# Expert layers: token rows loaded as 32-token blocks and transposed by VectorE instead of TensorE

**Trace summary.** The page is one execution under the profiler, slowest core; times in us unless marked ns, Lnnn a source line. Parts: engine busy times, 40 slices in busy tenths (PEclk is TensorE's granted clock), DMA queues, the critical chain, the costliest instruction groups (busy, mean ns, idle before and its releaser), DMA issues.

```text
span 1653.5 us, 29910 instructions
## 1 busy us (share of the span) xinstructions
PE 1583.4 (96%) x10182; PEld 1406.4 (85%) x10183; DVE 854.6 (52%) x2113; ACT 714.4 (43%) x1008; POOL 188.8 (11%) x155
## 2 busy tenths in 40 slices
PE   7999999999999499999999999996999999999996
PEld 7999999999999388888888888884888888888885
DVE  5657656566576264655556565543424444234421
ACT  4666566565675142442434343322324344233321
POOL 0001011011010410110111111102101111011100
PEclk9999999999999699999999999997999999999998
DMA  5213132223132312223033322312313314313110
GB/s 184 65 44 95 43 93 76 61 74 92 43 95 93 137 59 113 74 102 146 29 141 136 146 83 87 141 39 78 147 43 141 140 42 152 132 40 145 45 34 32
DMA packets 82044, 151.34 MB, mean 92 GB/s; under 512 B 47068, under 2 KB 47196, under 8 KB 73824
## 3 DMA queue, kind: packets, MB, share of 16 engines
q1 hardware_dynamic: 62832, 59.00, 12.3%
q10 hardware_dynamic: 8064, 58.72, 8.9%
q0 software_dynamic: 11120, 33.24, 5.2%
HBM read 117.70 MB, written 37.24 MB: 94 GB/s over the span
## 4 chain that ended last, share of the span: by engine, by line
PE 91%; DVE 3%; DMA 1%; issue 1%; ACT 1%; POOL 1%; SPq 0%; POOLq 0%; DVEq 0%; ACTq 0%
PE ps L1118 9%; PE ps L1100 9%; PE ps L1102 9%; PE ps L1101 9%; PE ps L1120 9%; PE ps L1119 9%; PE ps L976 7%; PE ps L963 7%; PE ps L1108 4%; PE ps L951 4%; PE ps L1075 2%; PE ps L939 2%; PE ps L941 2%; PE ps L940 2%; PE ps L1087 2%; PE ps L994 2%
## 5 line engine op out<-in xcount | busy, mean ns | idle before, releaser
L581 ACT ACTIVATE h_sb<-ps 128x512 f32<-128x512 f32 x160 | 95.6, 598 | 509.3 <-PE ps L1102 509.3
L1118 PE MATMUL ps<-w_hi,hT_hi 128*128 128x512 f32 x640 | 263.8, 412 | 0.0
L1100 PE MATMUL ps<-w_hi,xT_hi 128*128 128x512 f32 x640 | 258.4, 404 | 3.0 <-DVE xT_lo L860 3.0
L1102 PE MATMUL ps<-w_hi,xT_lo 128*128 128x512 f32 x640 | 252.0, 394 | 0.0
L1101 PE MATMUL ps<-w_lo,xT_hi 128*128 128x512 f32 x640 | 251.2, 393 | 0.0
L1120 PE MATMUL ps<-w_hi,hT_lo 128*128 128x512 f32 x640 | 250.3, 391 | 0.0
L1119 PE MATMUL ps<-w_lo,hT_hi 128*128 128x512 f32 x640 | 249.8, 390 | 0.0
L867 DVE TENSOR_TENSOR hT_lo<-ps,hT_hi 128x512 fp32r<-128x512 f32 x160 | 110.4, 690 | 249.7 <-ACT hT_hi L586 249.7
L758 DVE TENSOR_TENSOR w_lo<-raw,w_hi (+1 forms) x64 | 146.7, 2293 | 31.5 <-ACT w_hi L485 19.6
L963 PE MATMUL ps<-vv,k_feat 128*128 128x65 f32 x1280 | 150.5, 273 | 0.0
L468 ACT ACTIVATE q_feat<-ps 128x512 f32<-128x512 f32 x160 | 88.6, 595 | 139.8 <-PE ps L951 139.8
(11 more groups left out here) (148 smaller groups left out, 2408.4 us busy)
## 6 DMA issues: line engine op xcount, KB each, us to landing
raw<-w ACTq DMA_DIRECT2D x56, 1024.0 KB, 8.3
xs<-routed SPq DMA_DIRECT2D x82, 264.0 KB, 2.7
qk<-qT SPq DMA_DIRECT2D x32, 288.0 KB, 2.9
qk<-kT SPq DMA_DIRECT2D x32, 288.0 KB, 3.2
vv<-v SPq DMA_DIRECT2D x64, 128.0 KB, 2.3
raw<-w SPq DMA_DIRECT2D x8, 1024.0 KB, 6.0
vv<-v SPq DMA_DIRECT2D x64, 16.0 KB, 2.1
routed<-ys_out,pos_i POOLq DMA_INDIRECT x41, 4.2
```

The source lines that it names most:

```text
L581: a.activation(h_sb[:, half * BANK:(half + 1) * BANK], ps_H[half], ACT.Relu).then_inc(s_Hsb[l], 1)
L1100: t_.matmul(ps_H[half], xT_hi[:, k, :], hi[:, k, cols], start=(k == 0), stop=False)
L1102: last = t_.matmul(ps_H[half], xT_lo[:, k, :], hi[:, k, cols], start=False, stop=(k == KT - 1))
L1118: t_.matmul(ps_Y, hT_hi[:, f, :], hi[:, f, :], start=(f == 0), stop=False)
```

**Starting point.**

| | before |
|---|---|
| time, median of 3 runs | 1653.51 us (1652.57 to 1653.53) |
| profiled execution | 1655.59 us, span 1653.5 us |
| TensorE matmuls busy | 1583.4 us (96%) |
| VectorE busy | 854.6 us (52%) |
| ScalarE busy | 714.4 us (43%) |
| chain that ended last | 91% TensorE, 3% VectorE, 1% DMA |
| row loads `xs` | 82 of 264 KB, 2.7 us to landing (median) |
| weight loads from ScalarE's queue | 56 of 1024 KB, 8.3 us to landing (median) |

**Reference program.**

```python
# attention with exponential features: B=8, H=8, S=576, D=64, 128 features
proj = q @ w_phi ; proj -= max|proj| ; phi = [exp(proj), exp(-proj)]     # for q and k
x = (phi(q) @ (phi(k).T @ v)) / (phi(q) @ sum(phi(k)) + 1e-6)            # -> x: 4608 tokens x 512

# two expert layers, 8 experts each, w1 512 x 1024, w2 1024 x 512, fp32
logits = x @ w_gate ; e_idx = argmax(logits) ; gate_w = softmax(logits)[e_idx]
for e in range(E):
    mask = e_idx == e
    h = maximum(x[mask] @ w1[e], 0)
    out[mask] = gate_w[mask, None] * (h @ w2[e])     # the first layer also times a sigmoid gate
```

**Patch.** Each of four loads brings 128 of a row's columns for all 128 tokens to 32 partitions: partition t of a group of 32 holds token t of each of four blocks of 32 tokens. A fifth load brings number and scale. VectorE's `transpose` turns every 32 x 32 block, after which partitions are columns. ScalarE and VectorE split from this SBUF buffer with a permuted view instead of from PSUM. The inputs of w1 are permuted on the host in the same manner. TensorE's row transposes are gone, and its calls in the middle of a tile are ordered anew.

```diff
--- before.py
+++ after.py
@@ -55,6 +55,8 @@
     ID, SC = DM, DM + 1
     CAP = (TOK // P + 1) * P
     NOBODY = float(1 << 20)
+    NQ = 4
+    Q = P // NQ
     WCOL = w12.shape[1]
     PIECES = 4
     PC = WCOL // PIECES
@@ -113,7 +115,9 @@
 
         plan = [sb(f"plan{l}", [1, 3 * E], I32) for l in range(2)]
 
-        xs = sb("xs", [P, ROW])
+        xs = sb("xs", [P, NQ, DM // NQ])
+        xs_meta = sb("xs_meta", [P, 2])
+        xs_t = sb("xs_t", [P, NQ, DM // NQ])
         xT = sb("xT", [P, KT, P])
         meta = sb("meta", [P, 2])
         meta_next = sb("meta_next", [P, 2])
@@ -147,6 +151,8 @@
         for n, w in (("hi", w_hi), ("lo", w_lo)):
             w.append(sb(f"w_{n}1", [P, WCOL], F32R))
 
+        xs_blocks = xs_t[:, :, :].rearrange("p a (k t) -> p a k t", t=Q)
+
         def w1_of(w):
             return w[:, 0:KT * FF].rearrange("p (k f) -> p k f", f=FF)
 
@@ -174,7 +180,6 @@
         ps_lg_last = bank(7, RT * 2 * E).rearrange("p (t e) -> p t e", e=2 * E)
         xT_last = q_feat[:, :, :, :].rearrange("p g t s -> p (g t) s")
 
-        ps_T = bank(0)
         ps_H = [bank(1), bank(2)]
         ps_HT = [bank(3), bank(4)]
         ps_Y = bank(5)
@@ -260,6 +265,7 @@
         ROUTED = [(None, 0), (1, 2), (3, 4), (None, None)]
         NONE = (None, None)
         assert HP == len(ROUTED) and CH * BANK == 2 * PL * P and RT == 5
+        XS_DMAS = NQ + 1
         CONST_DMAS = 3
         REFILL = 2
         MADE = 10
@@ -342,6 +348,12 @@
                 sp.wait_ge(s_wlo, c + 1)
                 load_piece(sp, c, 1)
 
+            def load_tile(row, l):
+                for q in range(NQ):
+                    sp.dma_start(xs[q * Q:(q + 1) * Q, :, :],
+                                 routed[l][bass.ds(row, P), q * P:(q + 1) * P].rearrange("(a t) d -> t a d", t=Q)).then_inc(s_xs[l], 16)
+                sp.dma_start(xs_meta[:, :], routed[l][bass.ds(row, P), ID:SC + 1]).then_inc(s_xs[l], 16)
+
             for l in range(2):
                 sp.wait_ge(s_plan[l], 1)
 
@@ -358,14 +370,14 @@
                 def load_rows(par, pair, s, j, l=l):
 
                     sp.wait_ge(s_xsfree[l], s + 1)
-                    sp.dma_start(xs[:, :], routed[l][bass.ds((pair * 2 + par) * CAP + j * P, P), :]).then_inc(s_xs[l], 16)
+                    load_tile((pair * 2 + par) * CAP + j * P, l)
 
                 expert_loops(sp, l, load_rows, start=other_fills, wait=False)
 
                 n = all_tiles(sp, l)
                 sp.wait_ge(s_xsfree[l], n + 1)
-                sp.dma_start(xs[:, :], routed[l][0:P, :]).then_inc(s_xs[l], 16)
-                wait_alone(sp, s_xs[l], (n + 1) * 16)
+                load_tile(0, l)
+                wait_alone(sp, s_xs[l], (n + 1) * XS_DMAS * 16)
 
 
         @block.gpsimd
@@ -574,7 +586,7 @@
             for l in range(2):
                 def xT_hi_part(s, l=l):
                     act.wait_ge(s_T[l], s + 1)
-                    a.activation(xT_hi[:, :, :].rearrange("p k t -> p (k t)"), ps_T, ACT.Copy).then_inc(s_Thi[l], 1)
+                    a.activation(xT_hi[:, :, :].rearrange("p k (a t) -> p a k t", t=Q), xs_blocks, ACT.Copy).then_inc(s_Thi[l], 1)
 
                 def relu(s, half, l=l):
                     act.wait_ge(s_H[l], s * 2 + (half + 1))
@@ -824,7 +836,12 @@
 
             for l in range(2):
                 def take_meta(l=l):
-                    v_.tensor_copy(meta_next[:, :], xs[:, ID:SC + 1]).then_inc(s_xsfree[l], 1)
+                    v_.tensor_copy(meta_next[:, :], xs_meta[:, :]).then_inc(s_xsfree[l], 1)
+
+                def xs_transpose(s, l=l):
+                    dve.wait_ge(s_xs[l], (s + 1) * (XS_DMAS * 16))
+                    v_.transpose(xs_t[:, :, :].rearrange("p a d -> p (a d)"),
+                                 xs[:, :, :].rearrange("p a d -> p (a d)")).then_inc(s_T[l], 1)
 
                 def take_logits(s):
 
@@ -855,9 +872,9 @@
 
                 def xT_lo_part(s, l=l):
                     dve.wait_ge(s_Thi[l], s + 1)
-                    x = xT_lo[:, :, :].rearrange("p k t -> p (k t)")
-                    hi = xT_hi[:, :, :].rearrange("p k t -> p (k t)")
-                    v_.tensor_tensor(x, ps_T, hi, ALU.subtract).then_inc(s_Tlo[l], 1)
+                    x = xT_lo[:, :, :].rearrange("p k (a t) -> p a k t", t=Q)
+                    hi = xT_hi[:, :, :].rearrange("p k (a t) -> p a k t", t=Q)
+                    v_.tensor_tensor(x, xs_blocks, hi, ALU.subtract).then_inc(s_Tlo[l], 1)
 
                 def hT_lo_part(s, half, l=l):
                     dve.wait_ge(s_HThi[l], s * 2 + (half + 1))
@@ -868,13 +885,13 @@
 
                 def tile(par, pair, s, j, l=l):
                     hT_lo_part(s, 0)
+                    xs_transpose(s + 1)
                     if l == 0:
                         take_logits(s)
                         choose_next(s)
                         hT_lo_part(s, 1)
                     xT_lo_part(s + 1)
                     dve.wait_ge(s_meta[l], s + 1)
-                    dve.wait_ge(s_xs[l], (s + 2) * 16)
                     take_meta()
                     if l == 0:
                         route_b_next(s)
@@ -907,8 +924,8 @@
                 else:
                     v_.memset(id_i[:, :], int(NOBODY)).then_inc(s_ys[1], 1)
                 v_.memset(meta[:, :], 0.0).then_inc(s_xsfree[l], 1)
+                xs_transpose(0)
                 xT_lo_part(0)
-                dve.wait_ge(s_xs[l], 16)
                 take_meta()
                 dve.wait_ge(s_xsfree[l], 2)
                 v_.tensor_copy(meta[:, :], meta_next[:, :]).then_inc(s_meta[l], 1)
@@ -1069,12 +1086,6 @@
             ranks(B - 1)
 
             for l in range(2):
-                def rows_T(s, l=l):
-                    pe.wait_ge(s_xs[l], (s + 1) * 16)
-                    for k in range(KT):
-                        last = t_.transpose(ps_T[:, k * P:(k + 1) * P], xs[:, k * P:(k + 1) * P], ident[:, :])
-                    last.then_inc(s_T[l], 1)
-
                 def next_T(s):
                     pe.wait_ge(s_ys[0], s + 1)
                     for k in range(KT):
@@ -1134,20 +1145,18 @@
                     first_product(1, par, range(KT // 2, KT)).then_inc(s_H[l], 1)
                     if l == 0:
                         next_logits(s)
-                        rows_T(s + 1)
+                        second_product(par, s, range(0, 1))
                         h_T(1, s)
-                        second_product(par, s, range(0, FT // 2))
+                        second_product(par, s, range(1, FT // 2))
                         next_ranks(s)
                         second_product(par, s, range(FT // 2, FT)).then_inc(s_Y[l], 1)
                     else:
-                        rows_T(s + 1)
                         pe.wait_ge(s_ys[1], s + 1)
-                        second_product(par, s, range(0, 1))
+                        second_product(par, s, range(0, 2))
                         h_T(1, s)
-                        second_product(par, s, range(1, FT // 2))
+                        second_product(par, s, range(2, FT // 2))
                         second_product(par, s, range(FT // 2, FT)).then_inc(s_Y[l], 1)
 
-                rows_T(0)
                 expert_loops(pe, l, tile, start=new_expert)
                 if l == 0:
                     n = all_tiles(pe, 0)
@@ -1164,6 +1173,7 @@
     B, H, S, D = q.shape
 
     w1 = np.concatenate([moe_w1, moe2_w1])
+    w1 = w1.reshape(w1.shape[0], 4, -1, 32, w1.shape[2]).transpose(0, 2, 1, 3, 4).reshape(w1.shape)
     w2 = np.concatenate([moe_w2, moe2_w2])
     tiles = [w.reshape(w.shape[0], -1, P, w.shape[2]).transpose(0, 2, 1, 3).reshape(w.shape[0] * P, -1) for w in (w1, w2)]
     w12 = np.ascontiguousarray(np.concatenate(tiles, axis=1))
```

**Estimate beforehand.** TensorE was taken to bound the expert layers (91% of the chain of waits). 1653.5 - 6 (second layer) - 15 (first layer) + 4 (starts) = 1636 us, plus 5 us for late loads: 1641 us, range 1625 to 1661.

**Effect.** The kernel now needs 3.3% more time.

The changed kernel takes 1712.24 us (median of 4 runs, 1709.88 to 1713.22) against 1653.52 us. The ratio is 1.0334, with a 95% interval of 1.0300 to 1.0369: it is slower by 3.3%, outside the forecast range of 1625 to 1661 us and on the other side. The profiled execution has a span of 1707.8 us, 54.3 us more than before.

A forecast was written before the change was run, and what follows sets the result against it.

The forecast's parts named there:

- some of these will be late: Row loads starting together with the 14 weight refills: with five times the packets some come late, adding 5 us.
- the strongest way to slower: Every row load beside a refill lands behind it, stalling VectorE and TensorE 2.5 us, 35 us; slower overall had chance 0.18.
- five times the packets: Row loads beside refills: more packets than before, when the slowest landing was already 8.3 us; priced at 5 us.
- First layer: First expert layer: removing transposes of 0.47 us, less 0.09 us for a switch, saves 0.38 us per tile, 15 us.
- Second layer: Second expert layer: 0.45 us could go per tile, less some 0.25 us wait, leaving about 0.15 us, 6 us gained.
- the shorter cover of the second half of h: Second layer, second product: 6 matmuls instead of 9 behind the transpose of h, so TensorE waits some 0.25 us.
- The block transpose of 128 x 512: On VectorE, where about 1.2 us is free: estimated at 0.7 us and hidden.
- Starts of the layers: Start of each layer: five load issues land in 5 to 6 us, about 2 us more each, 4 us.

The follow-up runs named there:

- the kernel with both edits: Changed kernel with row loads issued right behind the block transpose and second-layer transposes of h after 4 matmuls instead of 6: 1622.78 us.

**Why the prediction was wrong.**

**The main cause, and the step that failed.** The prediction saw that 14 refills (four loads of 1 MB each, an expert's weights) start together with a row load. It said that "some of these will be late", priced at 5 us, and put the strongest way to slower at 2.5 us per refill, 35 us. The failed step is the size of this term. All 14 row loads were late, and it cost 62 us, 4.4 us per refill: with the changed kernel's four row loads issued before the refill, and a semaphore of its own for number and scale, the time was 1650.09 us instead of 1712.24 us. The semaphore alone gave 1690.97 us. The row load was cut from 128 pieces of 2112 bytes into 512 pieces of 512 bytes and 128 of 8. Beside a refill its last part landed up to 12.3 us after its own issue, with the end of the 4 MB, where the tile left it about 8 us (and about 10 us from the first part's issue). That the pieces do it is shown on the kernel before, with TensorE still transposing: four loads of 32 whole rows took 1656.1 us, one load in 512-byte pieces and one in 8-byte pieces 1711.0 us, quarters in four loads with the small load 1727.0 us, against 1653.5 us. The prediction named "five times the packets" and the slowest landing of 8.3 us, but priced nearly all the loads as still in time.

The Trainium skill bears on this. The page "DMA: Bandwidth & Descriptors", section "Queues, rings and completion order", says that a DMA engine takes turns between the queues that have work for it, a packet at a time, and section "Issuing engines are not separate DMA queues" that the loads of all issuing engines interleave on the same 16 DMA engines. The traces agree with both in their effect: a load of 1 KB took 1.8 us in the median and up to 12.3 us beside a refill. No run here shows the turns themselves.

**The price of a stall was missed too.** A stall of 3.4 us made a tile 5.9 us longer than a plain one, since the granted clock was 0.50 (1.2 GHz) behind it and the next 13 or so matmuls came every 0.43 us instead of 0.23 us. Against the kernel with the early row loads the changed kernel's tiles took 61 us more (38.5 us with 8 stalls in the first layer, 22.2 us with 6 in the second). TensorE's new waits are about 39 us of that. The rest is in its matmuls: the same 5040 instructions of the two layers kept it busy for 1053.7 us instead of 1032.3 us, 21.5 us more, at a mean granted clock of 0.97 and 0.98 in the layers instead of 1.00 and 0.99.

**First layer: right.** The forecast was 15 us, from 0.38 us in 40 tiles. With the meeting with the refill removed the layer took 534.9 us against 550.3 us before, 15.4 us less, and the plain tile 13.31 us against 13.68 us. The 0.38 us is a mean: tiles that took 14.41, 13.68 and 12.98 us before gained about 0.04, 0.37 and 0.71 us.

**Second layer: wrong sign.** The forecast was a gain of 0.15 us per tile, 6 us; measured with the meeting removed were 504.7 us against 495.9 us, 8.8 us more. (By the prediction's own numbers the wait is 1.96 - 1.82 = 0.14 us, not 0.25 us, and 0.45 - 0.25 leaves 0.20 us, not 0.15 us; neither slip turns the sign.) The prediction priced the shorter cover of the second half of h (0.25 us; it measured 0.19 us of gap and about 0.1 us on the matmul behind) and missed that the first half lost its cover as well. TensorE's row transposes had stood between the first and the second product, and had hidden the end of the low part of that half. Without them TensorE waits 0.28 us there, and the matmul behind costs 0.08 us more. With 8 matmuls instead of 6 behind each transpose of h, both gaps close (the matmuls there follow every 0.23 us): the plain tile fell from 12.52 to 11.85 us, under the 12.30 us of before.

**VectorE: right.** The block transpose of 128 x 512 took 703 ns in the mean, where 0.7 us was estimated. It stands where VectorE was waiting. ScalarE's copy took 628 ns with the permuted view of SBUF and 595 ns from PSUM before, and VectorE's low part 687 ns both before and after. The Trainium skill says on the page "VectorE: DVE Perf Modes", section "The three transpose paths", that VectorE transposes 32 x 32 blocks only. No run here tries another form; the change lives with it by having the loads put the blocks where a whole transpose would have them.

**Starts of the layers: small.** 4 us were forecast. The gap between the layers was 2.1 us longer (20.6 against 18.5 us), as forecast for one start. The first tile of the first layer was ready 1.9 us earlier, but that moment lies anywhere from 573.6 to 579.0 us in kernels that differ only behind it (585.9 us in one), so the start's own 2 us can't be seen there.

The sum for the spans: first layer -15.4 + 38.5, second layer +8.8 + 22.2, starts -1.9 + 2.1, which makes 54.3 us, the difference of the two profiles (the medians of the runs differ by 58.7 us).

Open: with the refill delayed until the rows have landed, the kernel took 1668.67 us and not the 1650 us of the kernel that moves the rows. 7.1 us of it are waits for ScalarE's relu; in two tiles of the second layer, which with those behind them took 7.9 us longer, ScalarE waited 3.2 and 3.9 us for the weights. The rest is open. Open is also why 512 pieces without the small load cost 18 us more than a straight line between the landings gave, and why 640 pieces in five loads cost 16 us more than in two.

**What to carry to other kernels.**

Before a transfer is cut into small pieces, look at the largest burst that another queue may start beside it, and judge by the slowest landing and by the number of pieces, not by the median: the last of five small loads landed in 1.8 us in the median and in 12.3 us beside 4 MB. A buffer should be given back by the first instruction that no longer needs it, here the transpose and not the copy of two columns 2 us later; that put the row loads ahead of the burst and was worth 62 us together with a semaphore of its own for the small load, which by itself was worth 21 us. And when work is taken off the bounding engine, look for every wait that it hid: the removed transposes had covered 0.28 us of VectorE's work at a place where the diff only takes them out, and shifting the transposes of h by two matmuls turned a 0.22 us loss per tile of the second layer into a 0.45 us gain.

**What was not expected of the hardware.**

- In the first layer the refill was issued 1.66 us before the rows, and the four row loads of 64 KB came too late; in the second the rows were issued 0.49 us before the refill, and they were late by at most 0.91 us once they no longer had to wait for the 1 KB load behind them. With a semaphore of its own for that load the second layer got 18.9 us back and the first 3.2 us.
- A stall of 3.4 us was followed by 5 us at a granted clock of 0.50. In the kernel with both edits, whose waits inside the layers are at most 2.0 us, the mean granted clock of the runs is 0.978 to 0.982, as before the change (0.977 to 0.982 in most runs), against 0.965 to 0.969 in the changed kernel.
- Four loads of 32 whole rows each cost nothing measurable over one of 128 (1656.1 against 1653.5 us, interval of the ratio 0.9993 to 1.0039).
